# First MLP's weight blocks: plain ones stored from the resident split weights, GpSimd making only the four differences, in another order of SP's stores

## What was changed

- SP stores operands 1, 2 and 3 of the first MLP's 18 pieces from `weights` (`store_kept`, three stores of 256 KB a piece): the hi and lo parts of these blocks already lie there. Pieces 0 to 4 follow the stage loads of chunks 7 to 11; two pieces go before each of the first four groups of four prepared operands, one before each later group until all 18 are stored.
- GpSimd makes only operands 5, 7, 6, 4 for these pieces (PREP_1): 72 in place of 126. The second MLP's 112 stay as they were.
- The first 16 operands use `stage_c` and a new buffer `prep_temp`; GpSimd starts on them without waiting for `val_done`, and waits for it ahead of piece 4. The next 56 use `prep_early`, the others `prep_a` and `prep_b`; `prep_c` is gone.
- An operand lies in DRAM, in the buffers and in the ring as hi (256 columns), then lo, for both k, where hi and lo alternated by 128.
- SP's order: 28 stores of prepared operands before ring load 0, 3 more before load 1, 3 before 2, 2 before 3, 2 before 4. In pass 0 a later ring load is followed by two stores, every third by one, up to operand 72 (load 25). Then none follows until load 5 of pass 1; in passes 1 to 4 loads 5 to 28 are followed by one store, every sixth by two: 28 a pass. The loads of the next piece's blocks go out partly before the store they went after, as soon as `prep_summed` shows that the block is free.
- New waits: ring load 0, the first combo_hi and GpSimd's piece 18 wait for `kept_in_stored`; ring load 24, VectorE's first gated1 and piece 18 for `kept_out_stored`; split_part 2 of pass 0 for all of `prep_early`'s stores; the first x_sum for `prep0_stored`. Gone: `copy_out2`'s wait for a store.

The diff, without the two places in TensorE's functions and the shapes in DRAM that only follow the new order of hi and lo:

```diff
-PREP = (1, 5, 2, 3, 7, 6, 4)
+PREP_1 = (5, 7, 6, 4)
+PREP_2 = (1, 5, 2, 3, 7, 6, 4)
+KEPT = (1, 2, 3)
...
+MADE_0 = 16
+MADE_1 = 4 * PIECES_1
+MADE = MADE_1 + 7 * (PIECES - PIECES_1)
...
+def made(piece, n=0):
+    return 4 * piece + n if piece < PIECES_1 else MADE_1 + 7 * (piece - PIECES_1) + n
+def made_of(at):
+    if at < MADE_1:
+        return at // 4, PREP_1[at % 4]
+    return PIECES_1 + (at - MADE_1) // 7, PREP_2[(at - MADE_1) % 7]
...
-        prep_c = over(chain_at + 6 * N, "prep_c", [P, U])
...
+        prep_temp = over(temp_at + 5 * N, "prep_temp", [P, U])
...
         raw_loaded = [sem(f"raw_loaded{b}") for b in range(4)]
+        kept_in_stored, kept_out_stored = sem("kept_in_stored"), sem("kept_out_stored")
+        prep0_stored = [sem(f"prep0_stored{b}") for b in range(2)]
...
-        def prep_out(at):
-            if at < 12 * 7:
-                return prep_early[:, at % 3, :]
-            if at < PIECES_1 * 7:
-                return (prep_a, prep_b, prep_c)[at % 3][:, :]
-            return (prep_a, prep_b)[at % 2][:, :]
-        def prep_place(at):
-            piece, i = at // 7, PREP[at % 7]
+        def prep_buffer(at):
+            if at < MADE_0:
+                return (stage_c, prep_temp)[at % 2][:, :], prep0_stored[at % 2], at // 2
+            if at < MADE_1:
+                b, used = (at - MADE_0) % 3, (at - MADE_0) // 3
+                return prep_early[:, b, :], prep_stored[b], used
+            return (prep_a, prep_b)[(at - MADE_1) % 2][:, :], prep2_stored[(at - MADE_1) % 2], (at - MADE_1) // 2
+        def operand_place(piece, i):
             if piece < 12:
-                return w1_in[piece, :, ORDER_1.index(i), :, :, :]
+                place = w1_in[piece, :, ORDER_1.index(i), :, :]
+            elif piece < PIECES_1:
+                place = w1_out[ORDER_1.index(i), :, piece - 12, :, :]
+            elif piece < PIECES_1 + 8:
+                place = w2_in[piece - PIECES_1, :, ORDER_2.index(i), :, :]
+            else:
+                place = w2_out[ORDER_2.index(i), :, piece - PIECES_1 - 8, :, :]
+            return place
+        def kept(piece, i):
+            if piece < 12:
+                unit_at, at = (val_at if piece % 2 else gate_at)(piece // 2 + 6 * (i == 3)), 2 * P * (i != 1)
+            else:
+                unit_at, at = out_at(piece - 12 + 6 * (i != 1)), 2 * P * (i == 3)
+            return weights[:, unit_at:unit_at + 2 * U].rearrange("p (l n) -> p l n", l=2)[:, :, at:at + 2 * P]
...
+            def store_kept(piece):
+                for i in KEPT:
+                    done = kept_in_stored if piece < 12 else kept_out_stored
+                    sp.dma_start(operand_place(piece, i), kept(piece, i).bitcast(F32)).then_inc(done, DMA)
             def store_prepared(at):
-                piece, n = at // 7, at % 7
+                piece, i = made_of(at)
+                more = piece + 1 < PIECES
+                if more and i in (6, 4):
+                    sp.wait_ge(prep_summed, 4 * piece + {6: 3, 4: 4}[i])
+                    load_raw(piece + 1, {6: 0, 4: 3}[i])
...
-                done = prep_stored[at % 3] if at < PIECES_1 * 7 else prep2_stored[at % 2]
-                place = prep_place(at).rearrange("p a l n -> p (a l n)")
-                sp.dma_start(place, prep_out(at)).then_inc(done, DMA)
-                if piece + 1 < PIECES:
-                    if n == 4:
-                        load_raw(piece + 1, 1)
-                    if n == 5:
-                        load_raw(piece + 1, 0)
-                    if n == 6:
-                        load_raw(piece + 1, 2)
-                        load_raw(piece + 1, 3)
+                buf, done, _ = prep_buffer(at)
+                sp.dma_start(operand_place(piece, i), buf.rearrange("p (l n) -> p l n", l=2)).then_inc(done, DMA)
+                if more and i in (7, 4):
+                    load_raw(piece + 1, {7: 1, 4: 2}[i])
...
                 if p == 0:
-                    at = 7 * (n // 2) + 6
+                    if n == 0:
+                        sp.wait_ge(kept_in_stored, DMA * 12 * len(KEPT))
+                    if n == 2 * n_units(p):
+                        sp.wait_ge(kept_out_stored, DMA * 6 * len(KEPT))
+                    last = made(n // 2, 3)
                     if n >= 2 * n_units(p):
-                        at = 7 * (PIECES_1 - 1) + PREP.index(order(p)[(n - 2 * n_units(p)) // 2])
-                    for b in range(3):
-                        sp.wait_ge(prep_stored[b], DMA * ((at - b) // 3 + 1))
+                        last = made(PIECES_1 - 1, 3)
+                    if n < 2 * n_units(p) or n == 2 * n_units(p) + 4:
+                        for at in range(max(last - 2, 0), last + 1):
+                            _, done, used = prep_buffer(at)
+                            sp.wait_ge(done, DMA * (used + 1))
...
+                c = u // 3
+                if u % 3 == 2 and c >= 7:
+                    store_kept(c - 7)
+            stored = 5
...
-            for b in range(4):
+            for b in (0, 1, 3, 2):
...
-            for upto, loads in ((6, (0,)), (7, (1,)), (8, (2, 3)), (9, (4,))):
-                while prepared < 7 * upto:
+            for upto, n in ((28, 0), (31, 1), (34, 2), (36, 3), (38, 4)):
+                while prepared < upto:
+                    if prepared % 4 == 0:
+                        for _ in range(2 if prepared < 16 else 1):
+                            if stored < PIECES_1:
+                                store_kept(stored)
+                                stored += 1
...
-                for n in loads:
-                    load_ring(0, n)
+                load_ring(0, n)
...
-                    for _ in range(3 if prepared < PIECES_1 * 7 else 1):
-                        if prepared < 7 * PIECES:
-                            store_prepared(prepared)
-                            prepared += 1
+                    if p == 0 and prepared < MADE_1:
+                        many = min(2 if n % 3 else 1, MADE_1 - prepared)
+                    elif 0 < p < MLP1 and 5 <= n < 29:
+                        many = 2 if n % 6 == 0 else 1
+                    else:
+                        many = 0
+                    for _ in range(many):
+                        store_prepared(prepared)
+                        prepared += 1
...
                 b11, b12, b21, b22 = (raw[:, b, :] for b in range(4))
-                for n, i in enumerate(PREP):
-                    at = 7 * piece + n
-                    if n < 4:
-                        pool.wait_ge(raw_loaded[(0, 1, 2, 3)[n]], DMA * (piece + 1))
+                first = piece < PIECES_1
+                for n, i in enumerate(PREP_1 if first else PREP_2):
+                    at = made(piece, n)
+                    for b in {5: (0, 1) if first else (1,), 7: (3,) if first else (), 4: (2,) if first else (),
+                              1: (0,), 2: (2,), 3: (3,)}.get(i, ()):
+                        pool.wait_ge(raw_loaded[b], DMA * (piece + 1))
...
-                    both = prep_out(at).rearrange("p (a l n) -> p a l n", a=2, l=2)
-                    hi, lo = both[:, :, 0, :], both[:, :, 1, :]
-                    src = src.rearrange("p (a n) -> p a n", a=2)
-                    late = at - PIECES_1 * 7
-                    if late >= 2:
-                        pool.wait_ge(prep2_stored[at % 2], DMA * (late // 2))
-                    elif late < 0 and at >= 3:
-                        pool.wait_ge(prep_stored[at % 3], DMA * (at // 3))
+                    buf, done, used = prep_buffer(at)
+                    hi, lo = buf[:, 0:2 * P], buf[:, 2 * P:4 * P]
+                    if used:
+                        pool.wait_ge(done, DMA * used)
...
-            pool.wait_ge(val_done, C1)
             for piece in range(PIECES):
-                if piece == 12:
+                if piece == MADE_0 // 4:
+                    pool.wait_ge(val_done, C1)
+                if piece == PIECES_1:
...
-                if piece == PIECES_1:
-                    for b in range(2):
-                        pool.wait_ge(prep_stored[b], DMA * 7 * PIECES_1 // 3)
+                    pool.wait_ge(kept_in_stored, DMA * 12 * len(KEPT))
+                    pool.wait_ge(kept_out_stored, DMA * 6 * len(KEPT))
...
                 for k in range(2):
-                    at = (order(p).index(i) % 4) * 4 * P + k * 2 * P
-                    w = ring[:, slot(p, n), at:at + 2 * P]
-                    w_hi, w_lo = w[:, 0:P], w[:, P:2 * P]
+                    at = (order(p).index(i) % 4) * 4 * P + k * P
+                    w_hi, w_lo = ring[:, slot(p, n), at:at + P], ring[:, slot(p, n), at + 2 * P:at + 3 * P]
...
+                    act.wait_ge(kept_in_stored, DMA * 12 * len(KEPT))
...
+                if at == 2:
                     for b in range(3):
-                        act.wait_ge(prep_stored[b], DMA * 28)
+                        act.wait_ge(prep_stored[b], DMA * ((MADE_1 - MADE_0 - b + 2) // 3))
...
```

(12 more changed lines are left out.)

22 lines of the change are left out of this document (8 added, 14 removed).

## The program it belongs to

```python
x = chunked_softmax_attention(q, k, v)          # 8 x 8 heads x 576 x 64, chunks of 64 keys and queries
x = x.transpose(0, 2, 1, 3).reshape(4608, 512)
gate = 1 / (1 + exp(-(x @ w_gate)))             # 512 x 1536
x = (gate * (x @ w_val)) @ w_out                # first MLP: 512 x 1536 twice, 1536 x 512
h = x @ w_in                                    # second MLP: 512 x 2048
g = where(h >= 1, h, where(h <= -1, 0, (h + 1)**2 / 4))
out = g @ w_out2                                # 2048 x 512
```

## Baseline

| | |
|---|---|
| median of three runs | 1815.92 us |
| profiled execution | 1820.97 us |
| its span in the profile | 1819.2 us |
| TensorE busy | 1693.9 us, 93% |
| VectorE busy | 1116.5 us, 61% |
| ScalarE busy | 787.6 us, 43% |
| GpSimd busy | 510.2 us, 28% |
| moved by DMA | 489.39 MB, mean 269 GB/s |

### One profiled run, no edit

The page is one execution under the profiler, slowest core; times in us unless marked ns, Lnnn a source line. Parts: engine busy times, 40 slices in busy tenths (PEclk is TensorE's granted clock), DMA queues, the critical chain, the costliest instruction groups (busy, mean ns, idle before and its releaser), DMA issues.

```text
span 1819.2 us, 27186 instructions
## 1 busy us (share of the span) xinstructions
PE 1693.9 (93%) x9972; PEld 1647.3 (91%) x9972; DVE 1116.5 (61%) x1603; ACT 787.6 (43%) x1257; POOL 510.2 (28%) x690
## 2 busy tenths in 40 slices
PE   7999948767899999999999999999999999999999
PEld 6999848766889889888999999999999999999999
DVE  5434514337455845594674475876958858678685
ACT  2222312223333433343344355756657656565563
POOL 7738757577523733373300000000000000000000
PEclk9999968888999999999999999999999999999999
DMA  7537579888989898899878768887777877778775
GB/s 181 153 111 225 184 258 299 273 271 286 331 272 303 316 350 282 294 326 329 286 272 281 288 250 285 304 268 279 283 246 296 286 271 286 252 286 281 251 286 177
DMA packets 178852, 489.39 MB, mean 269 GB/s; under 512 B 53280, under 2 KB 90144, under 8 KB 149664
## 3 DMA queue, kind: packets, MB, share of 16 engines
q1 hardware_dynamic: 127456, 457.76, 72.6%
q10 hardware_dynamic: 51264, 29.90, 6.6%
HBM read 406.32 MB, written 81.26 MB: 268 GB/s over the span
## 4 chain that ended last, share of the span: by engine, by line
PE 50%; DMA 4%; DVE 3%; issue 1%; ACT 0%; ACTq 0%; DVEq 0%
PE banks L715 8%; PE banks L738 8%; PE banks L717 8%; PE banks L716 8%; PE banks L740 8%; PE banks L739 8%; DMA out_dram<-y 2%; DMA tile_in<-v_dram 1%; DVE split_lo L1404 1%; PE banks L589 1%; DMA ring<-w_in_split 1%; DMA x_scratch<-y 0%; DVE combo_lo L1294 0%; DVE y L1409 0%; DVE g L1357 0%
## 5 line engine op out<-in xcount | busy, mean ns | idle before, releaser
L715 PE MATMUL banks<-combo_hi,ring 128*128 128x384 f32 x1512 | 527.1, 349 | 71.7 <-DMA ring<-w_in_split 60.7
L717 PE MATMUL banks<-combo_hi,ring 128*128 128x384 f32 x1512 | 514.5, 340 | 0.0
L716 PE MATMUL banks<-combo_lo,ring 128*128 128x384 f32 x1512 | 514.2, 340 | 0.0
L738 PE MATMUL banks<-split_hi,ring 128*128 128x384 f32 x1092 | 369.3, 338 | 23.5 <-issue 8.9
L715 PEld LDWEIGHTS banks<-combo_hi,ring 128*128 128x128 f32 x1512 | 290.4, 192 | 86.6 <-DMA ring<-w_in_split 64.6
L739 PE MATMUL banks<-split_lo,ring 128*128 128x384 f32 x1092 | 366.6, 336 | 0.0
L740 PE MATMUL banks<-split_hi,ring 128*128 128x384 f32 x1092 | 366.5, 336 | 0.0
L957 ACT ACTIVATE chain<-banks 128x384 f32<-128x384 f32 x324 | 156.1, 486 | 313.4 <-PE banks L717 309.3
L716 PEld LDWEIGHTS banks<-combo_lo,ring 128*128 128x128 f32 x1512 | 291.1, 193 | 0.0
L717 PEld LDWEIGHTS banks<-combo_hi,ring 128*128 128x128 f32 x1512 | 290.4, 192 | 0.0
L1404 DVE TENSOR_TENSOR split_lo<-g,split_hi 128x768 fp32r<-128x768 f32 x234 | 238.9, 1025 | 41.5 <-ACT split_hi L1033 39.8
(11 more groups left out here) (111 smaller groups left out, 2205.5 us busy)
## 6 DMA issues: line engine op xcount, KB each, us to landing
ring<-w_out_split SPq DMA_DIRECT2D x119, 1024.0 KB, 5.7
ring<-w_in_split SPq DMA_DIRECT2D x108, 1024.0 KB, 5.5
ring<-w_in_split SPq DMA_DIRECT2D x108, 768.0 KB, 7.2
w_in_split<-prep_early SPq DMA_DIRECT2D x84, 256.0 KB, 2.9
ring<-w_out_split SPq DMA_DIRECT2D x35, 512.0 KB, 5.8
raw<-pieces_dram SPq DMA_DIRECT2D x136, 128.0 KB, 4.3
tile_in<-q_k_dram ACTq DMA_DIRECT2D x90, 192.0 KB, 4.5
w_out_split<-prep_a SPq DMA_DIRECT2D x42, 256.0 KB, 5.8
```

The source lines that it names most:

```text
L715: pe.matmul(ps, w_lo, hi, start=first and k == 0, stop=False, skip_group_check=more)
L716: pe.matmul(ps, w_hi, lo, start=False, stop=False, skip_group_check=more)
L717: last = pe.matmul(ps, w_hi, hi, start=False, stop=k == 1, skip_group_check=more)
L738: pe.matmul(ps[:, j, :], w_lo, hi, start=first and k == 0, stop=False, skip_group_check=more)
```

## A guess before measuring

The prediction took pass 0's late weight loads, paced by stores of prepared pieces, as the main loss. Pass 0 −101 and passes 1 to 4 −12 gave −113 us: 1703 us on the median, range 1684 to 1730.

## Measured

The kernel now needs 4.8% less time.

| | before | after |
|---|---|---|
| median | 1817.26 us (4 runs) | 1731.28 us (4 runs, 1727.23 to 1732.66) |
| ratio | | 0.9524, 95% interval 0.9504 to 0.9543 |
| profiled execution, its span | 1820.97, 1819.2 us | 1732.66, 1730.8 us |
| TensorE, GpSimd busy | 93%, 28% | 97%, 25% |

The kernel is 86 us faster, 4.8%. The direction was forecast; the time, 1703 us, was 28 us too low, and the measured one lies 1 us above the range.

A forecast was written before the change was run, and what follows sets the result against it.

The forecast's parts named there:

- Pass 0: First pass, up to its y11 store: ends at 361 us against 461.9, DMA at 302 GB/s setting it, −101 us.
- The rate of DMA in pass 0: Pass 0, load 5 to load 25: 37.0 MB at 302 GB/s take 122 us, landed at 342.
- Passes 1 to 3: Middle passes, between y11 stores: 160 us each, so −13, −7 and +4 us.
- Pass 4: Pass without attention: now carries preparation and the x2 load, +4 us (0 to +12).
- The output stages: Ends of passes: GpSimd idle there, so VectorE's split_lo falls from 1211 to 954 ns, worth 6 us a pass.
- Resident stores, new waits: Stores from `weights` moved to 58 to about 170 us, and added waits: each costed at 0, up to 5 us.
- The rest of the span: Everything outside passes 0 to 4 up to y11 of pass 4: unchanged at 728.6 us.
- rivals, 1: Pass 0: GpSimd and SP pace each other, not DMA; y11 at 384 us, 1726 us in all; chance 0.14.
- Rival 2: Pass 0's units: DMA doesn't bind, TensorE alone sets the pass; −146 us, some 1670 us; chance 0.07.
- Rival 3: Passes 1 to 4: denser in-unit preparation makes ring loads late, some 8 us each; +32, 1735 us; chance 0.06.
- Rival 4: Before pass 0: resident stores in strided 1 KB rows crawl and delay later loads; 1862 us at 45 GB/s; chance 0.03.
- Rival 5: GpSimd's early start doesn't happen before 119 us: some 10 us lost, 1713 us; chance counted within the forecast's 0.70.

The follow-up runs named there:

- experiment 7: Changed kernel with the second MLP's operands stored one per load from the first load of pass 1, done in pass 3: 0.9516 of before, 1730.66 us.
- experiment 8: Changed kernel plus second v buffer, with 32 second-MLP operands in each of passes 1 to 3 and 16 in pass 4: 0.9446 of before, 1719.02 us.
- experiment 9: Changed kernel plus second v buffer, one operand per load: from pass 1's first load, 1739.38 us; from load 5 with 13 left for pass 4, 1723.99 us.
- experiment 6: Changed kernel with the 28 operand stores of each of passes 1 to 4 spread over all 38 loads: 0.9547 of before, 1735.43 us.
- experiment 1: Changed kernel with ring loads 10 to 23 of pass 0 bringing half their columns: 0.9459 of before, 1721.51 us.

## Looking back

### Why the prediction was wrong, and where it was right

The sum missed by 24.6 us on the profiled spans (−88.4 in place of −113). Term by term:

- **Pass 0: −91.3 in place of −101.** The step that failed is "y11 comes 14.6 us later (six pairs of 2.08, two products of 1.04)". SP stores y11 behind ring load 36, and that load waits for its slot until the 12th pair of the output stage is done. The time from the first product of the stage to the store is 370.59 − 342.89 = 27.7 us, where I had 14.6. With it TensorE alone gives 333 + 27.7 = 361 and my sum gives 374, −88. The error was in reading the code of SP's order, and the trace of before could have shown it. There the first product of the stage stands at 415.67 and the store came 46.3 us behind it. So of the 91.3 us some 72.8 were won up to this product and 18.5 behind it.
- **The rate of DMA in pass 0 came out by luck.** The output stage was forecast at 342 + 4 = 346, measured 342.89, and the 37.0 MB from load 5 (issued at 224.0) to load 25 (landed at 345.1) moved at 306 GB/s, close to my 302. But the 302 came from 18 loads where the earlier trace rows spans 17. Counted rightly the kernel before had 15.6 us a unit, 285 GB/s (279 by the profile's window), at a DMA share of 0.87. With 285 the same sum gives 130 us for the 37.0 MB and an output stage 7 us later. The rate rose with the new order, which the prediction did not argue.
- **Passes 1 to 3: −9.1 in place of −16.** Mis-sized by 7 us, and by the wrong mechanism. I priced them by bytes over rate (160 us). The runs show that the bytes fit: with a second v buffer they take 157. What lay above was the loop of mix, copy, load of v and mix through one buffer. The trace of before hinted at it with 8.2 us in 7 waits, and I did not follow it. The forecast 157 to 162 for what would be seen was missed by less than a microsecond.
- **Pass 4: +10.5 in place of +4.** Its ends were 0 to +12. I let five slots held ahead absorb 5 us of the deficit of 1.1 us over ten units; that leaves 6, so the stated 4 did not even follow. It took 8.1 us more in the units and 2.3 in the output stage. Experiments 7, 8 and 9 show that the preparation costs this: with less or none of it pass 4 takes 129 to 133 us. That the ring gave back nothing fits the 11 us, but only 5.4 us stand as ring waits.
- **The output stages.** GpSimd's reads do slow VectorE as the earlier trace rows said (950 ns without, 1221 with). But GpSimd is not idle through the whole stage, since its stores go on to load 28 of a pass, the fifth of the stage (1087 ns in 500:535). The output stages of passes 1 and 2 shrank by 3.6 and 3.5 us and not by 6; those of 3 and 4, which had no preparation beside them before, grew by 3.1 and 2.3. In experiments 6 and 7 the order without idle output stages was as fast.
- **Resident stores, new waits: 0.** TensorE starts its first product of pass 0 on time (its stage ends at 219.8 us, before at 218.8) and waits for nothing between 120 and 220 us. GpSimd's split ended at 85.5, 2.8 us late, within the 0 to 5. The stores of `weights` to w_in landed in a median of 4.0 us. The wait for operand 71 held ScalarE's third `split_hi` for 4.4 us, but the 2.3 us at 342.89 were for ring load 24. Ring load 0 waited for `val_done` until 177.00 and not 163, and the fifth load was issued at 208.06, not by 200; TensorE did not wait for either.
- **The rest of the span: +1.5 in place of 0**, not explained; over the experiments it lay between 728.5 and 736.0 us. The sign "preparation ending near 1070" was a slip: load 28 of pass 4 comes ahead of the y11 that my own sum puts at 977. GpSimd ended at 983.6.

Of the rivals, 1 was 5 us from the result. Its price rests on the same miscount: 51 stores took the 132.6 us, 18.2 us a piece, which puts it some 9 us later. Its sign, over 20 us of GpSimd's time in waits for landed stores, did not come (2.4 us), and a full DMA speaks against it as the sole limit. But GpSimd waited 51 us for raws and SP held load 24 back, so a part of it is real, and experiment 1 does not say how large. Rival 2's rule, the about 358 GB/s in "Specifications" of DMA: Bandwidth & Descriptors in the Trainium skill, was not reached: DMA was busy for 0.96 of its time from load 6 to load 24, at 310 GB/s. The measured rate decides. Rival 3 was right about pass 4 alone. Rival 4 did not occur: TensorE waited for nothing between 120 and 220 us. Rival 5 would have cost 15 us, not 10.

The range was too narrow at its upper end: pass 0 missed by 9.7 us, passes 1 to 3 by 6.9, pass 4 by 6.5 and the rest by 1.5, all to one side, and none of the range covered a mistake in reading the order of SP.

### What to carry to other kernels

When a stage is measured between two stores, find which item of the queue the store stands behind, and check the distance from the work to the store in a trace before using it as a term. When many transfers fill DMA, the first to cost time need not be the large ones that were counted: look for the one whose buffer is reloaded on a loop no longer than its landing; a second buffer there cost no bytes and won 19 us. Background work moved between stages with DMA at 0.9 of its time or more won in one here what it lost in another. When a rate is taken between two items of a queue, count the items by name.

### What the runs showed of the hardware that was not expected

- A load of 96 KB with rows of 256 bytes had a median landing of 7.7 us in 205 to 340 us of the changed kernel and 6.9 in 400 to 500; the ring loads of 1024 KB beside it took 6.5 and 6.0, those of 768 KB 7.2 and 7.6. Ten times the bytes did not take longer.
- Two DMA issues of about 0.65 us each on ScalarE, put ahead of a copy of 0.49 us, delayed 28 rounds by 27.7 us in all, while the waits for v fell by 12.4; the whole came out 0.4% slower, with intervals that just overlap.
